# Seven products for eight in a dense layer's second matmul, and fewer GpSimd operations in the routing

## Chip, cores and metric

The kernel runs on one core of a Trainium2 chip, in one launch. The metric is the device time of one execution in microseconds. TensorE multiplies into PSUM, VectorE (DVE), ScalarE (ACT) and GpSimd (POOL) work elementwise, SyncE (SP) issues most DMAs.

## What is computed

Three layers follow each other on 3072 tokens of 384 values: an attention with a state that is updated token by token (4 batches, 8 heads, 768 steps, 48 values), a mixture of 8 experts of which each token takes the likeliest one, and a dense layer with ELU. The last two matter here:

```python
def _moe_ref(x, expert_emb, tau, w1, w2):          # x: (3072, 384), w1: (8, 384, 1024), w2: (8, 1024, 384)
    ...
    expert_idx = np.argmax(logits, axis=1)
    ...
    gate_w = probs[np.arange(N), expert_idx]
    for e in range(E):
        mask = expert_idx == e
        h = np.maximum(x[mask] @ w1[e], 0.0)
        out[mask] = gate_w[mask, None] * (h @ w2[e])

def _moe2_ref(x, w_in, w_out):                     # w_in: (384, 2048), w_out: (2048, 384)
    h = x @ w_in
    g = np.where(h > 0.0, h, np.exp(np.minimum(h, 0.0)) - 1.0)
    return g @ w_out
```

## The kernel before

Each float32 product of the last two layers is made of three float16 ones: an operand is scaled by SC = 1024 and split into a high and a low half, and high x high, high x low and low x high are added in PSUM. Making the halves takes one operation of ScalarE (the high half) and one of VectorE (the rest, scalar_tensor_tensor) for each tensor.

Four stages follow each other. **Attention** (to 299 us) isn't touched. **Routing** (`route`, to 342 us): the logits, the one-hot of each token's expert, its place in the order sorted by expert (`pos_f`), and from that `perm`, the token at each place. For this, VectorE compares the number of every lane with `pos_lo` (L1260, three thirds of 24 tiles, 128x1024 each), and TensorE multiplies these 0/1 matrices by `in_tile_hi` and `in_tile_lo`. As soon as `perm` is there, GpSimd gathers the 24 tiles of rows by indirect DMA (L943). Beside this the weights of expert 0 come in. `Weights` holds one list of pieces for each expert e: (e, 0..2) of w1, (e, 3..6) of w2, (e, 7) of w_in and (e, 8) of w_out for the dense layer. A piece is loaded by SyncE into one of three slots of `stage` (L914) once the piece three places ahead in the list is done; ScalarE makes its high half (L920), VectorE the low one (L935). For pieces 2 to 6 of expert 0 GpSimd makes the low half (L929), for which ScalarE scales the piece in place as well (L922).

**Experts** (`experts`, to 581.6 us): for each expert a group of 352 sorted columns, eight steps of a hidden chunk (L1403, nine matmuls) and its output two steps later (L1414, nine matmuls), then a tail of 64 columns, run once or more by a loop: 72 matmuls L1442 to the hidden layer, then 72 matmuls L1452. L1452 needs both halves of the hidden values, of which VectorE's L1563 makes the low one, after ScalarE's L1505 and L1506. In step m of expert e's group, ScalarE and VectorE also split piece (e + 1, m), in step 7 both (e + 1, 7) and (e + 1, 8); behind step 7 come the copies of the group's output (L1499 on ScalarE, L1556 on VectorE), then the tail. All engines but TensorE work strictly in the order of the program. Expert 0's group also turns the gathered rows (L1383), which VectorE and ScalarE gate first.

**Dense** (`dense`, to 958.1 us): 6 blocks of 512 tokens, 16 chunks f of 128 hidden values. A hidden chunk takes nine matmuls of 512 columns (L1621), ScalarE copies it from PSUM (L1677), VectorE takes the minimum with zero (L1706), ScalarE the exponential (L1679), VectorE the value (L1709), ScalarE the high half (L1687), VectorE the low one (L1716). The product with w_out is twelve matmuls of 384 columns (L1638), four groups of 128 tokens by three, two chunks behind the hidden one. The order on TensorE is hidden(f + 2), output(f). At a block's end the four banks are copied to rows (L1693 on ScalarE, L1721 on VectorE) and sent to the tokens' places by GpSimd with an indirect DMA for each 128 tokens (L1736).

## Time and profile before

| | us |
|---|---|
| median of 3 runs (968.0 to 969.57) | 969.1 |
| profiled execution | 969.15 |
| its span | 967.2 |
| TensorE (PE) busy | 882.9 (91%) |
| VectorE busy | 570.6 (59%) |
| ScalarE busy | 563.5 (58%) |
| GpSimd busy | 265.7 (27%) |

Busy shares are averages over the four stages. The table of stages, and in it what TensorE lacks to full, tells where an instruction less is time less. The chain of waits tells what ended last; matmuls are pipelined, so the time of a run of matmuls divided by their number is the pitch, while the duration of one matmul (some 0.3 us) isn't.

### The profile page before, as it was taken

What the parts mean: (1) busy time and instruction counts of PE and PEld (TensorE: products, weight loads), DVE (VectorE), ACT (ScalarE), POOL (GpSimd) and SP (SyncE); (2) the same over time, 40 slices, a digit from 0 to 9 for tenths busy, and PEclk for the clock granted to TensorE, in tenths of its full rate; (3) what the DMA queues carried; (4) which work ended last, traced back from release to release, by engine and by line L of the source; (5) the groups of instructions that cost most, each with busy time, mean ns of one, the idle gap of its engine ahead of it and who ended that gap; (6) DMA issues with size and microseconds to landing.
All of it is one profiled execution on the core that took longest, in us unless ns stands there. A gap on an engine that the chain in (4) does not pass through costs nothing.

```text
span 967.2 us, 27558 instructions
## 1 busy us (share of the span) xinstructions
PE 882.9 (91%) x11625; PEld 601.4 (62%) x11625; DVE 570.6 (59%) x985; ACT 563.5 (58%) x1072; POOL 265.7 (27%) x329
## 2 busy tenths in 40 slices
PE   2899989998887479999999999999999999999995
...
GB/s 322 26 136 154 142 129 128 136 129 125 73 25 103 100 207 197 161 137 150 144 152 157 22 2 1 1 4 30 1 34 1 1 33 0 33 0 0 34 1 33
DMA packets 38687, 78.81 MB, mean 81 GB/s; under 512 B 4392, under 2 KB 27056, under 8 KB 38576
## 3 DMA queue, kind: packets, MB, share of 16 engines
...
q0 software_dynamic: 3072, 9.44, 2.9%
...
q14 instruction: 25, 0.20, 0.1%
...
## 4 chain that ended last, share of the span: by engine, by line
PE 57%; POOL 3%; ACT 3%; DVE 3%; issue 2%; DMA 0%; DVEq 0%; ACTq 0%; POOLq 0%
PE bank L1638 18%; PE bank L1621 18%; PE bank L1403 8%; PE bank L1414 8%; POOL rows_or_y L943 3%; PE bank L1452 2%; PE bank L1442 1%; ACT o_rows L1693 1%; DVE in_lane L1260 1%; PE bank L1088 1%; DMA rows_or_y<-x_rows,perm 0%; PE bank L1102 0%; DVE t_lo L1563 0%; POOL out L1736 0%; ACT t_hi L1505 0%
## 5 line engine op out<-in xcount | busy, mean ns | idle before, releaser
L1621 PE MATMUL bank<-rows_or_y,wd 128*128 128x512 f16 (+1 forms) x864 | 201.7, 379 | 1.3 <-DVE rows_or_y L1566 1.3
L1638 PE MATMUL bank<-wd,gd_hi 128*128 128x384 f16 x768 | 187.4, 326 | 1.3 <-DVE gd_lo L1716 0.7
L1736 POOL DMA_INDIRECT out<-o_rows,dest x24 | 25.5, 1062 | 550.9 <-POOLq L1745 497.4
L1621 PEld LDWEIGHTS bank<-rows_or_y,wd 128*128 128x128 f16 x864 | 84.4, 98 | 93.3 <-DVE rows_or_y L1566 1.4
L1638 PE MATMUL bank<-wd,gd_lo 128*128 128x384 f16 x384 | 125.2, 326 | 0.0
L1638 PEld LDWEIGHTS bank<-wd,gd_hi 128*128 128x128 f16 x768 | 74.6, 98 | 62.7 <-DVE gd_lo L1716 3.5
L694 DVE CAST_PREDICATED merge<-pair_mask,bankA 128x512 f16<-128x512 uint16 x120 | 85.1, 709 | 38.1 <-PE bankA L397 37.5
L1709 DVE SCALAR_TENSOR_TENSOR gd<-hd_exp,hd 128x512 f32<-128x512 f32 x96 | 66.5, 693 | 66.8 <-ACT hd_exp L1679 66.8
L1716 DVE SCALAR_TENSOR_TENSOR gd_lo<-gd,gd_hi 128x512 f16<-128x512 f32 x96 | 66.5, 692 | 64.4 <-ACT gd_hi L1687 64.4
L1687 ACT ACTIVATE gd_hi<-gd 128x512 f16<-128x512 f32 x96 | 60.5, 630 | 69.1 <-DVE gd L1709 69.0
L1677 ACT ACTIVATE hd<-bank 128x512 f32<-128x512 f32 x96 | 57.2, 596 | 70.6 <-PE bank L1621 70.5
L1403 PE MATMUL bank<-xs_t,we 128*128 x576 | 95.7, 315 | 1.5 <-DVE xs_t L1521 1.4
L1414 PE MATMUL bank<-h_hi,we 128*128 128x352 f16 x384 | 93.9, 313 | 0.0
L1679 ACT ACTIVATE hd_exp<-hd_neg 128x512 f32<-128x512 f32 x96 | 60.4, 629 | 47.9 <-DVE hd_neg L1706 47.9
L574 ACT CAST y_inv<-bankA 128x512 f16<-128x512 f32 x120 | 70.8, 590 | 22.2 <-PE bankA L419 20.4
L1706 DVE TENSOR_SCALAR hd_neg<-hd 128x512 f32<-128x512 f32 x96 | 41.0, 427 | 65.7 <-ACT hd L1677 65.6
L570 ACT CAST x_inv<-bankA 128x512 f16<-128x512 f32 x96 | 56.3, 587 | 39.6 <-PE bankA L408 39.3
L1403 PEld LDWEIGHTS bank<-xs_t,we 128*128 128x128 f16 x576 | 56.4, 98 | 30.8 <-issue 2.1
L935 DVE SCALAR_TENSOR_TENSOR we<-stage,we 128x768 f16<-128x768 f32 (+1 forms) x51 | 54.9, 1077 | 9.1 <-ACT we L920 9.1
L1414 PE MATMUL bank<-h_lo,we 128*128 128x352 f16 x192 | 60.0, 312 | 0.0
L1543 DVE TENSOR_TENSOR h_lo<-h,h_hi 128x352 f16<-128x352 f32 x64 | 33.5, 523 | 44.1 <-ACT h L1487 44.1
L397 PE MATMUL bankA<-x_inv,bt_hi 128*128 128x64 f16 x960 | 49.4, 194 | 9.1 <-DVE merge L694 2.9
...
## 6 DMA issues: line engine op xcount, KB each, us to landing
...
stage<-in_moe_w SPq DMA_DIRECT2D x32, 384.0 KB, 3.6
k_tok<-in_k_pad SPq DMA_DIRECT2D x24, 384.0 KB, 4.4
...
stage<-in_moe_w_in SPq DMA_DIRECT2D x8, 384.0 KB, 3.6
```

What stands on the lines that cost most here:

```text
L570: nc.scalar.copy(half_cols(x_inv[:, it.b], i, False), as_blocks(x_bank[:, :], i)).then_inc(s_x[i], 1)
L574: nc.scalar.copy(half_cols(y_inv[:, it.b], i, True), as_blocks(y_bank[:, :], i)).then_inc(s_yv[i], 1)
L694: nc.vector.copy_predicated(half_cols(merge[:, i], i, False), pair_mask[:, i, :].rearrange("p (n b) -> p n b", b=2 << i).unsqueeze(1) .to_ ...
L1403: last = nc.tensor.matmul(h_bank[m % 2][:, 0:GROUP], we1[:, par, a, c, P * m:P * m + P], xs[b][:, c, :], start=c == a == b == 0, stop=c == ...
L1414: last = nc.tensor.matmul(y_bank[c][:, 0:GROUP], we2[:, par, a, m, P * c:P * c + P], (h_lo if b else h_hi)[:, m % 4, :], start=m == a == b ...
L1621: last = nc.tensor.matmul(h_bank[f % 4][:, :], wd1[:, a, c, P * f:P * f + P], y_t[:, b, c, bass.ds(blk * NB, NB)], start=c == a == b == 0, ...
L1638: last = nc.tensor.matmul(o_bank[s][:, 0:DM], (g_lo if a else g_hi)[:, f % 4, P * s:P * s + P], wd2[:, b, f, :], start=f == a == b == 0, s ...
L1677: nc.scalar.activation(h[:, f % 4], h_bank[f % 4][:, :], ACT.Copy, scale=1 / SC / SC).then_inc(s_h, 1)
L1679: nc.scalar.activation(h_exp[:, f % 4], h_neg[:, f % 4], ACT.Exp).then_inc(s_exp, 1)
L1687: nc.scalar.activation(g_hi[:, f % 4], g_32[:, f % 4], ACT.Copy, scale=SC).then_inc(s_gh, 1)
L1709: nc.vector.scalar_tensor_tensor(out=g_32[:, f % 4], in0=h_exp[:, f % 4], scalar=-1.0, in1=h[:, f % 4], op0=ALU.add, op1=ALU.max).then_inc ...
L1716: nc.vector.scalar_tensor_tensor(out=g_lo[:, f % 4], in0=g_32[:, f % 4], scalar=SC, in1=g_hi[:, f % 4], op0=ALU.mult, op1=ALU.subtract).th ...
```

## The change

In the dense layer two chunks of hidden values (a pair p) and two halves of 128 tokens form a 2 x 2 block matrix A, two chunks of w_out and its two halves of 192 columns (HD) a matrix B. Their product is made of seven block products in place of eight: A11 B11, A12 B21, A22 T4, S3 T3, S1 T1, S2 T2 and S4 B22, where the S are sums of A's blocks and the T sums of B's. The blocks are of 256 tokens (12 blocks, NB = 256, 8 pairs each). Each of the seven is three matmuls of 192 columns, accumulated over the pairs in four banks; the hidden pair is 18 matmuls of 256 columns. TensorE's order is hidden(p + 4), output(p). VectorE makes five sums of the values and, at a block's end, seven combining steps from the banks; ScalarE copies the first product. The relu of -h on ScalarE takes the place of VectorE's minimum. GpSimd sends two tiles of rows a block.

The T are made in the experts' stage: for each expert GpSimd makes four subtractions of 192 columns from piece (e, 8) (`Weights.add`), ScalarE and VectorE split their results (`sums_high`, `sums_low`), behind step 7 of the group. Pieces (e, 7) and (e, 8) are now split in step 7 of expert e itself, not of expert e - 1, and stand behind (e + 1, 6) in the list. In the routing, GpSimd makes the low halves of pieces 2 to 4 alone; 5 and 6 go to VectorE at the start of the experts' stage, where (0, 7) and (0, 8) were. `in_tile_hi` is made by VectorE behind the first third of the lane comparisons, and the comparisons' inputs are float32. `y_t` and `x_t` share one buffer, shifted by 416 columns, and `wd2` lies over the gathered rows. The core of the diff:

```diff
+    def turn(self, e, j):
+
+        if j < 7:
+            return j if e == 0 else NPC * e + j - 2
+        return NPC * e + j + 7 if e < E_N - 1 else NPC * e + j
...
-                [self.wd2[:, a, 2 * e:2 * e + 2, :] for a in range(2)])
+        return (slot[:, 0:3 * HD].rearrange("p (k d) -> p k d", k=3),
+                [self.wd2[:, e, a, 0:3, :] for a in range(2)])
 
     def by_gpsimd(self, e, j):
 
-        return e == 0 and 2 <= j < 7
+        return e == 0 and 2 <= j < 5
...
+    def add(self, pool, e):
+
+        self.staged(pool, e, 8)
+        need(pool, self.s_sl, e)
+        b = self.slot(e, 8)[:, 0:4 * HD].rearrange("p (k d) -> p k d", k=4)
+        t = self.sums
+        for k, x, y in ((0, b[:, 3], b[:, 2]), (2, b[:, 1], b[:, 3]), (1, b[:, 1], t[:, 0]), (3, b[:, 0], t[:, 1])):
+            if k in (1, 3):
+                pool.wait_ge(self.s_sum, 4 * e + k)
+            self.nc.gpsimd.tensor_tensor(t[:, k], x, y, ALU.subtract).then_inc(self.s_sum, 1)
+
+    def sums_high(self, act, e):
+
+        act.wait_ge(self.s_sum, 4 * e + 4)
+        self.nc.scalar.activation(self.wd2[:, e, 0, 3:7, :], self.sums[:], ACT.Copy, scale=SC).then_inc(self.s_sh, 1)
+
+    def sums_low(self, dve, e):
+
+        dve.wait_ge(self.s_sh, e + 1)
+        self.nc.vector.scalar_tensor_tensor(out=self.wd2[:, e, 1, 3:7, :], in0=self.sums[:], scalar=SC,
+                                            in1=self.wd2[:, e, 0, 3:7, :], op0=ALU.mult,
+                                            op1=ALU.subtract).then_inc(self.s_sl, 1)
...
-    lanes = sb("lanes", [P, P], F16)
+    lanes = sb("lanes", [P, P])
...
-    pos_lo = sb("pos_lo", [P, NT], F16)
+    pos_lo = sb("pos_lo", [P, NT])
...
-        for j in range(2, 6):
+        nc.gpsimd.tensor_copy(not_after[:], not_upto[:]).then_inc(s_pc, 1)
+
+        for j in range(2, 5):
             weights.low_by_gpsimd(pool, j)
-
-        pool.wait_ge(s_pl, 1)
-        nc.gpsimd.tensor_tensor(in_tile_hi[:], in_tile[:], id_hi[:].unsqueeze(2).to_broadcast([P, NT, NT]),
-                                ALU.mult).then_inc(s_ids[0], 1)
-        weights.low_by_gpsimd(pool, 6)
...
-        weights.high(act, 0, 7)
-        weights.high(act, 0, 8)
...
+            if part == 0:
+                dve.wait_ge(s_pl, 1)
+                nc.vector.tensor_tensor(in_tile_hi[:], in_tile[:], over(id_hi[:], NT), ALU.mult).then_inc(s_ids[0], 1)
...
-        return [] if e == E_N else [m] if m < FC - 1 else [m, NPC - 1]
+        if m < FC - 1:
+            return [(e + 1, m)] if e + 1 < E_N else []
+        return [(e, 7), (e, 8)]
...
+        for e in range(E_N):
+            weights.add(pool, e)
...
+                if e == 0 and m == 4:
+                    weights.ready(pe, 0, 6)
...
+            weights.sums_high(act, e)
...
-        weights.low(dve, 0, 7)
-        weights.low(dve, 0, 8)
+        weights.low(dve, 0, 5)
+        weights.low(dve, 0, 6)
...
+            weights.sums_low(dve, e)
...
-    NB = 4 * P
+def dense(nc, ctx, sems, pers, weights, out):
+
+    perm, wd1, wd2, dest, y_t = (pers[n] for n in ("perm", "wd1", "wd2", "dest", "y_t"))
+    NB = 2 * P
     BLOCKS = NTOK // NB
-    LAG = 2
+    PAIRS = FC2 // 2
+    LAG = 4
+    FINAL_LAG = 6
+    RING = PAIRS
...
-    h = sb("hd", [P, 4, NB])
-    h_neg = sb("hd_neg", [P, 4, NB])
-    h_exp = sb("hd_exp", [P, 4, NB])
-    g_32 = sb("gd", [P, 4, NB])
-    g_hi = sb("gd_hi", [P, 4, NB], F16)
-    g_lo = sb("gd_lo", [P, 4, NB], F16)
-    o_rows = sb("o_rows", [P, 4, DM])
+    h = sb("hd", [P, 2, 2 * NB])
+    h_neg = sb("hd_neg", [P, 2, 2 * NB])
+    h_exp = sb("hd_exp", [P, 2, 2 * NB])
+    g_32 = sb("gd", [P, 2, 4, P])
+    g_sum = sb("gd_sums", [P, 2, 5, P])
+    g_hi = sb("gd_hi", [P, RING, 7, P], F16)
+    g_lo = sb("gd_lo", [P, RING, 7, P], F16)
+    first = sb("od_first", [P, HD])
+    upper = sb("od_upper", [P, 3, HD])
+    o_rows = sb("o_rows", [P, 2, DM])
...
+    A12, A22, A11, S3, S1, S2, S4 = range(7)
+    B21, B22, B11, T1, T2, T3, T4 = range(7)
+    PRODUCTS = [(A11, B11, 0, 0), (A12, B21, 0, 1), (A22, T4, 1, 0),
+                (S3, T3, 2, 1), (S1, T1, 1, 1), (S2, T2, 2, 0), (S4, B22, 3, 0)]
+    FREE_AFTER = {0: 2, 1: 6, 2: 3, 3: 7}
+    STARTS = {0: 0, 1: 2, 2: 3, 3: 6}
+    STOPS = {0: 1, 1: 4, 2: 5, 3: 6}
...
     def tensor(pe):
-        def hidden(blk, f):
-            k = blk * FC2 + f
-            need(pe, s_h, k - 3)
-            for c in range(DC):
+        def hidden(blk, p):
+            k = blk * PAIRS + p
+            need(pe, s_h, 2 * k - 6)
+            for j in range(2):
+                f = 2 * p + j
+                for c in range(DC):
+                    for a, b in ((0, 0), (0, 1), (1, 0)):
+                        last = nc.tensor.matmul(h_bank[p % 4][:, NB * j:NB * j + NB], wd1[:, a, c, P * f:P * f + P],
+                                                y_t[:, b, c, bass.ds(blk * NB, NB)], start=c == a == b == 0,
+                                                stop=c == DC - 1 and a == 1)
+            last.then_inc(s_hp, 1)
+
+        def output(blk, p):
+            k = blk * PAIRS + p
+            for i, (left, right, to, half) in enumerate(PRODUCTS):
+                if i in (0, 3):
+                    pe.wait_ge(s_gl, 2 * k + (1 if i == 0 else 2))
+                if p == 0 and i == STARTS[to] and follows(blk):
+                    if to == 0:
+                        pe.wait_ge(s_of, blk)
+                    pe.wait_ge(s_oc, 7 * blk - 7 + FREE_AFTER[to])
                 for a, b in ((0, 0), (0, 1), (1, 0)):
-                    last = nc.tensor.matmul(h_bank[f % 4][:, :], wd1[:, a, c, P * f:P * f + P],
-                                            y_t[:, b, c, bass.ds(blk * NB, NB)], start=c == a == b == 0,
-                                            stop=c == DC - 1 and a == 1)
-            last.then_inc(s_hp, 1)
-
-        def output(blk, f):
-            if f == 0:
-                need(pe, s_oa, blk)
-                need(pe, s_od, blk)
-            pe.wait_ge(s_gl, blk * FC2 + f + 1)
-            for s in range(4):
-                last = add_to_rows(f, s)
-            if f == FC2 - 1:
+                    last = nc.tensor.matmul(o_bank[to][:, HD * half:HD * half + HD], (g_lo if a else g_hi)[:, p, left, :],
+                                            wd2[:, p, b, right, :], start=p == a == b == 0 and i == STARTS[to],
+                                            stop=p == PAIRS - 1 and a == 1 and i == STOPS[to], skip_group_check=True)
+            if p == PAIRS - 1:
                 last.then_inc(s_op, 1)
...
+            for p in range(PAIRS):
+                hidden(blk + (p + LAG) // PAIRS, (p + LAG) % PAIRS)
+                output(blk, p)
...
-            for f in range(FC2 - 4):
-                hidden(blk, f + LAG)
-                output(blk, f)
-            hidden(blk, FC2 - 2)
-            hidden(blk, FC2 - 1)
-            output(blk, FC2 - 4)
-            output(blk, FC2 - 3)
-            for s in range(4):
-                for f in range(FC2 - 2, FC2):
-                    if s == 0:
-                        pe.wait_ge(s_gl, blk * FC2 + f + 1)
-                    last = add_to_rows(f, s)
-                last.then_inc(s_op, 1)
+            ahead = LAG
+            for p in range(PAIRS):
+                while ahead < min(PAIRS, FINAL_LAG + p + 1, LAG + 2 * p + 2):
+                    hidden(blk, ahead)
+                    ahead += 1
+                output(blk, p)
...
+        def expand(blk, p):
+            k = blk * PAIRS + p
+            act.wait_ge(s_hp, k + 1)
+            nc.scalar.activation(h_neg[:, p % 2], h_bank[p % 4][:, :], ACT.Relu, scale=-1 / SC / SC).then_inc(s_h, 1)
+            need(act, s_g, 5 * k - 9)
+            nc.scalar.activation(h[:, p % 2], h_bank[p % 4][:, :], ACT.Copy, scale=1 / SC / SC).then_inc(s_h, 1)
+            act.wait_ge(s_h, 2 * k + 1)
+            nc.scalar.activation(h_exp[:, p % 2], h_neg[:, p % 2], ACT.Exp, scale=-1.0).then_inc(s_exp, 1)
+
+        def highs(blk, p):
+            k = blk * PAIRS + p
+            act.wait_ge(s_g, 5 * k + 1)
+            nc.scalar.activation(g_hi[:, p, 0:3], g_32[:, p % 2, 0:3], ACT.Copy, scale=SC).then_inc(s_gh, 1)
+            act.wait_ge(s_g, 5 * k + 5)
+            nc.scalar.activation(g_hi[:, p, 3:7], g_sum[:, p % 2, 1:5], ACT.Copy, scale=SC).then_inc(s_gh, 1)
+
+        def take_first(done):
+            act.wait_ge(s_op, done)
+            need(act, s_oc, 7 * done - 7)
+            nc.scalar.activation(first[:], o_bank[0][:, 0:HD], ACT.Copy, scale=1 / SC / SC).then_inc(s_of, 1)
...
+        def values(blk, p):
+            k = blk * PAIRS + p
+            g, t = g_32[:, p % 2], g_sum[:, p % 2]
+            dve.wait_ge(s_exp, k + 1)
+            need(dve, s_gl, 2 * k - 2)
+            nc.vector.scalar_tensor_tensor(out=g.rearrange("p q n -> p (q n)"), in0=h_exp[:, p % 2], scalar=-1.0,
+                                           in1=h[:, p % 2], op0=ALU.add, op1=ALU.max).then_inc(s_g, 1)
+            dve.wait_ge(s_g, 5 * k + 1)
+            nc.vector.tensor_tensor(t[:, 0:2], g[:, 0:4:2], g[:, 1:4:2], ALU.subtract).then_inc(s_g, 1)
+            nc.vector.tensor_tensor(t[:, 2], g[:, 3], g[:, 1], ALU.add).then_inc(s_g, 1)
+            dve.wait_ge(s_g, 5 * k + 2)
+            nc.vector.tensor_tensor(t[:, 3], g[:, 1], t[:, 1], ALU.subtract).then_inc(s_g, 1)
+            nc.vector.tensor_tensor(t[:, 4], t[:, 0], t[:, 1], ALU.add).then_inc(s_g, 1)
+
+        def lows(blk, p):
+            k = blk * PAIRS + p
+            for i, (lo, src) in enumerate(((slice(0, 3), g_32[:, p % 2, 0:3]), (slice(3, 7), g_sum[:, p % 2, 1:5]))):
+                dve.wait_ge(s_gh, 2 * k + i + 1)
+                nc.vector.scalar_tensor_tensor(out=g_lo[:, p, lo], in0=src, scalar=SC, in1=g_hi[:, p, lo],
+                                               op0=ALU.mult, op1=ALU.subtract).then_inc(s_gl, 1)
+
+        def combine(done):
+            def step(n, to, bank, half, plus, after):
+                dve.wait_ge(s_oc, 7 * done - 7 + after) if after else None
+                nc.vector.scalar_tensor_tensor(out=to, in0=o_bank[bank][:, HD * half:HD * half + HD], scalar=1 / SC / SC,
+                                               in1=plus, op0=ALU.mult, op1=ALU.add).then_inc(s_oc, 1)
+
+            dve.wait_ge(s_of, done)
+            need(dve, s_out, (done - 1) * 32)
+            u = [upper[:, i] for i in range(3)]
+            step(1, u[0], 2, 0, first[:], 0)
+            step(2, o_rows[:, 0, 0:HD], 0, 1, first[:], 0)
+            step(3, u[1], 2, 1, u[0], 1)
+            step(4, u[2], 1, 1, u[0], 0)
+            step(5, o_rows[:, 1, HD:DM], 1, 1, u[1], 3)
+            step(6, o_rows[:, 1, 0:HD], 1, 0, u[1], 0)
+            step(7, o_rows[:, 0, HD:DM], 3, 0, u[2], 4)
...
+            for p in range(PAIRS):
+                if p == LAG - 1 and follows(blk):
+                    combine(blk)
+                values(blk, p)
+                if p or follows(blk):
+                    lows(blk if p else blk - 1, (p - 1) % PAIRS)
         over_blocks(dve, body)
         body(BLOCKS - 1)
-        dve.wait_ge(s_out, (BLOCKS - 1) * 64)
-        for s in (1, 3):
-            dve.wait_ge(s_op, BLOCKS + s)
-            store(s).then_inc(s_od, 1)
+        lows(BLOCKS - 1, PAIRS - 1)
+        combine(BLOCKS)
...
+        def send_block(done):
+            need(pool, s_out, (done - 1) * 32)
+            nc.gpsimd.tensor_copy(dest[:], perm[:, bass.ds(done * 2 - 2, 2)]).then_inc(s_place, 1)
+            pool.wait_ge(s_place, 2 * done - 1)
+            pool.wait_ge(s_oc, 7 * done)
+
+            pool.sem_inc(s_place, 1)
+            for s in range(2):
+                nc.gpsimd.indirect_dma_start(
+                    out=out, out_offset=bass.IndirectOffsetOnAxis(ap=dest[:, s:s + 1], axis=0),
+                    in_=o_rows[:, s, :], in_offset=None).then_inc(s_out, 16)
```

## Rows read from the trace of the kernel before

**Rows 1.** Busy time by stage: columns are named in the first line.
```profile
core 0: us, PE busy (x) PEld busy (x) DVE busy (x) ACT busy (x) POOL busy (x), PEclk, DMA share, GB/s
...
384.30:581.60 197.30, 193.89 (x2376) 140.51 (x2376) 105.50 (x160) 113.47 (x235) 0.00 (x0) 1.00 0.39 117
581.60:958.10 376.50, 375.06 (x2016) 196.58 (x2016) 176.44 (x295) 184.75 (x305) 24.32 (x27) 1.00 0.03 11
```

**Rows 2.** The chain of waits: start us, us, what; an expert, dense chunks, block border.
```profile
430.23 4.03 PE bank L1414 x27
436.61 2.26 PE bank L1452 x72
...
589.81 1.94 PE bank L1621 x9
591.75 1.95 PE bank L1638 x12
...
650.21 2.12 PE bank L1638 x12
```

**Rows 3.** Groups of instructions by form: shapes, count | busy us, mean ns | idle before.
```profile
L1687 ACT ACTIVATE gd_hi<-gd 128x512 f16<-128x512 f32 x96 | 60.5, 630 | 69.1 <-DVE gd L1709 69.0
...
L1452 PEld LDWEIGHTS bank<-t_hi,we 128*128 128x128 f16 x480 | 21.7, 98 | 3.3 <-issue 3.3
...
L1563 DVE TENSOR_TENSOR t_lo<-t,t_hi 128x256 f16<-128x256 f32 x20 | 8.5, 425 | 11.6 <-ACT t L1506 11.5
...
L1566 DVE SCALAR_TENSOR_TENSOR rows_or_y<-bank,rows_or_y 128x192 f32 x10 | 3.6, 360 | 22.3 <-ACT rows_or_y L1508 22.3
...
L289 POOL TENSOR_TENSOR norm<-norm 128x32 f32<-128x32 f32 x5 | 1.3, 252 | 9.9 <-DVE norm L665 9.7
...
L1236 DVE SCALAR_TENSOR_TENSOR cand<-shifted,eidx 128x128 f32<-128x128 f32 x1 | 0.3, 291 | 0.0
```

**Rows 4.** VectorE in order of time at a block border.
```profile
648.04 0.69 DVE L1709 SCALAR_TENSOR_TENSOR gd<-hd_exp,hd 128x512 f32<-128x512 f32 x1 [0.69 <-ACT hd_exp L1679]
648.65 0.55 DVE L1721 TENSOR_SCALAR o_rows<-bank 128x384 f32<-128x384 f32 x1
```

**Rows 5.** The chain of waits at the very end: start us, us, what.
```profile
955.73 0.74 issue
...
960.28 0.96 POOL out L1736
```

**Rows 6.** VectorE and GpSimd in order of time, in the routing.
```profile
324.62 1.47 DVE L1235 TENSOR_TENSOR shifted<-lg,mx 128x64 f32<-128x64 f32 x1
326.12 0.23 DVE L1236 SCALAR_TENSOR_TENSOR cand<-shifted,eidx 128x64 f32<-128x64 f32 x1
...
324.37 1.64 POOL L929 TENSOR_TENSOR we<-stage,we 128x768 f16<-128x768 f32 x1 [3.41 <-ACT stage L922]
...
331.69 2.62 POOL L929 TENSOR_TENSOR we<-stage,we 128x768 f16<-128x768 f32 x1
```

**Rows 7.** The lane comparisons' line: durations in ns, min/median/max.
```profile
L1260 DVE TENSOR_TENSOR in_lane<-lanes,pos_lo x3: 1212/2183/2659, 330.6 to 335.3; 128x1024 f16<-128x1024 f16 x3
```

**Rows 8.** The engines in order of time around an expert's last step and tail.
```profile
427.46 0.37 SPq L914 DMA_DIRECT2D stage<-in_moe_w_out  x1
...
430.97 1.58 ACT L920 ACTIVATE wd<-stage 128x768 f16<-128x768 f32 x2
...
431.11 0.53 DVE L1543 TENSOR_TENSOR h_lo<-h,h_hi 128x352 f16<-128x352 f32 x1 [1.00 <-ACT h L1487]
431.84 1.83 DVE L935 SCALAR_TENSOR_TENSOR wd<-stage,wd 128x768 f16<-128x768 f32 x2 [0.20 <-ACT wd L920]
434.12 1.43 DVE L1556 SCALAR_TENSOR_TENSOR rows_or_y<-bank,rows_or_y 128x352 f32 x3 [0.45 <-ACT rows_or_y L1499]
...
436.61 0.19 PE L1452 MATMUL bank<-t_hi,we 128*128 128x64 f16 x1 [0.25 <-DVE t_lo L1563]
```

**Rows 9.** DMA issues: KB each, median us to landing.
```profile
stage<-in_moe_w_out SPq DMA_DIRECT2D x8, 384.0 KB, 3.2
```

**Rows 10.** VectorE at the end of expert 0's group, in order of time.
```profile
382.46 1.38 DVE L1556 SCALAR_TENSOR_TENSOR rows_or_y<-bank,rows_or_y 128x352 f32 x3
```

More of the change, by code:

```diff
@@ L931, in low @@
     def low(self, dve, e, j):
-        dve.wait_ge(self.s_hi, e * NPC + j + 1)
+        dve.wait_ge(self.s_hi, self.turn(e, j) + 1)
         src, dst = self.split(e, j)
@@ L1035, in half_of_tile @@
         gr, j = t // GT, t % GT
-        return x_t[:, gr % 2, part, :, P * j:P * j + P]
+        return xy[:, part, :, GT * P * (gr % 2) + P * j:GT * P * (gr % 2) + P * j + P]
     def sync(sp):
-        for j in range(NPC):
-            weights.load(sp, 0, j)
+        for j in range(7):
+            weights.load(sp, 0, j, (0, j - NSLOT) if j >= NSLOT else None)
     def gpsimd(pool):
@@ L1099, in logits @@
             rows = slice(LW * (gr % 4), LW * (gr % 4) + LW)
+            cols = slice(GT * P * (gr % 2), GT * P * (gr % 2) + GT * P)
             for c in range(DC):
                 for part in range(2):
-                    last = nc.tensor.matmul(lt_bank[gr // 4][rows, :], en_t[:, c, :], x_t[:, gr % 2, part, c, :],
+                    last = nc.tensor.matmul(lt_bank[gr // 4][rows, :], en_t[:, c, :], xy[:, part, c, cols],
                                             start=c == part == 0, stop=c == DC - 1 and part == 1)
@@ L1362, in pieces_with @@
     def pieces_with(e, m):
-        return [] if e == E_N else [m] if m < FC - 1 else [m, NPC - 1]
+        if m < FC - 1:
+            return [(e + 1, m)] if e + 1 < E_N else []
+        return [(e, 7), (e, 8)]
     def sync(sp):
-        for q in range(NPC, E_N * NPC):
-            weights.load(sp, q // NPC, q % NPC)
+        order = [(0, j) for j in range(7)] + [pair for e in range(E_N) for m in range(FC) for pair in pieces_with(e, m)]
+        for q in range(7, len(order)):
+            weights.load(sp, *order[q], order[q - NSLOT])
     def gpsimd(pool):
@@ L1494, in group @@
                         high_tile(t)
-                for j in pieces_with(e + 1, m):
-                    weights.high(act, e + 1, j)
+                for pair in pieces_with(e, m):
+                    weights.high(act, *pair)
+            weights.sums_high(act, e)
             for c in range(DC):
@@ L1550, in group @@
                         low_tile(t)
-                for j in pieces_with(e + 1, m):
-                    weights.low(dve, e + 1, j)
+                for pair in pieces_with(e, m):
+                    weights.low(dve, *pair)
+            weights.sums_low(dve, e)
             cols = bass.ds(col, GROUP)
@@ L1722, in vector @@
+        def body(blk):
+            for p in range(PAIRS):
+                if p == LAG - 1 and follows(blk):
+                    combine(blk)
+                values(blk, p)
+                if p or follows(blk):
+                    lows(blk if p else blk - 1, (p - 1) % PAIRS)
         over_blocks(dve, body)
         body(BLOCKS - 1)
-        dve.wait_ge(s_out, (BLOCKS - 1) * 64)
-        for s in (1, 3):
-            dve.wait_ge(s_op, BLOCKS + s)
-            store(s).then_inc(s_od, 1)
+        lows(BLOCKS - 1, PAIRS - 1)
```

188 lines of the change are left out of this document (67 added, 121 removed).

## Prediction

> **What bounds the kernel now.** I read the table of stages first [rows 1]. In the experts' stage TensorE is busy 193.89 of 197.3 us, in the dense stage 375.06 of 376.5 us; VectorE and ScalarE are busy about half of the time there. So in six tenths of the span a TensorE instruction less is time less, and work on the other engines is free until it makes TensorE wait. Then the chain of waits [rows 2]: in the dense stage it is nothing but groups of nine L1621 (1.94 us) and twelve L1638 (1.95 us), with a restart of 2.12 us behind the stores of each block; in the experts' stage it is matmuls too, except that the tail's second half (L1452) starts when L1563 is done. Ahead of both lies the routing, in which TensorE mostly waits: the chain runs there through VectorE (L1260), then through the row gathers. The profiled execution took 969.15 us, 1.95 us more than its span of 967.2, and the median of the runs is 969.1, so I work against 969.15.
>
> **Dense stage, TensorE.** The pitch of a matmul follows from the chain [rows 2]: 4.03/27 = 149.3 ns at 352 columns, 1.94/9 = 215.6 at 512, 1.95/12 = 162.5 at 384, 2.26/72 = 31.4 at 64. From 352 to 512 that is 0.414 ns a column, or 2.4 GHz, the higher of the two levels; the granted clock is 1.00 in the whole stage [rows 1]. The new widths lie between known ones. From 352 columns down at that slope I get 149.3 - 160 x 0.416 = 82.7 ns for 192 and 109.3 for 256; on the straight line from 64 to 352 they are 83.8 and 110.0. The first product keeps its columns in twice as many instructions: 864 x 215.6 = 186.3 us becomes 12 blocks x 8 pairs x 18 = 1728 x 109.3 = 188.9. The second one loses an eighth of its columns: 1152 x 162.5 = 187.2 becomes 12 x 8 x 21 = 2016 x 82.7 = 166.7. Together 355.6 (359.0 by the other line) against 373.5 before. The stage lasted 376.4, so 2.9 us were waits, 0.4 at each of five block borders and the rest at the start and the end. Eleven borders now: the four output banks are freed one after the other, while TensorE has a hidden pair (18 x 109.3 = 2.0 us) and six products' matmuls between them, so most of that is covered; I take 0.2 a border, 2.2, and leave nothing for the rest. 376.4 becomes 357.8: **-18.6 us**, between -22 (no wait at all, and 2.4 less for the ends) and -13 (the other line and 0.4 a border).
>
> **Is the cover there?** A pair now lasts 1.97 + 1.74 = 3.70 us on TensorE. VectorE: 0.69 for the value itself at 512 elements [rows 4]; the first sum, 256 elements, 0.43 as L1563; three sums of 128 at 0.29 as L1236 [rows 3]; the low halves 0.69 for 512 and about 0.56 for 384. That is 3.24 us in durations. Back to back a duration overlaps the next by about 0.08 (0.69 begins at 648.04, the next at 648.65 [rows 4]), so some 2.8. The seven combining steps of a block, at 0.36 each (L1566, 192 elements from PSUM), are 2.5 us, 0.3 a pair. VectorE: 3.1 of 3.70, at most 3.56. ScalarE: four operations of 512 elements at 0.63 at most (L1687) and one of 384, some 0.52 [rows 3], are 3.0 in durations; the copy of the first product adds 0.04 a pair. Neither is the bound. The chain of one pair (expand 1.8, values 1.8, high halves behind the next pair's expand, low halves behind the next pair's values) is some 9 us, and TensorE runs four pairs, 14 us, ahead. ScalarE's relu takes the place of VectorE's L1706: hidden.
>
> **The end.** Before, four sends leave GpSimd 1.27 us apart while the last rows are still being made, the last at 960.28, 2.2 us after TensorE's last work, where the dense stage ends at 958.1 [rows 1, 5]. Now everything comes after it: copy of the first product 0.4 (its size costs 0.36 on VectorE), seven combining steps 2.1, GpSimd's start-up of 0.74 (the "issue" row), a send, the next 1.27 later: 4.5 us. **+2.3 us** (+1.5 to +3).
>
> **Routing.** One of VectorE's operations with two SBUF inputs, L1235 with 64 elements, took 1.47 us beside L929, where L1236 behind it, of the same size, took 0.23; it ended with GpSimd's operation, 326.09 against 326.01 [rows 6]. The piece in question (j = 5) leaves GpSimd: -1.2. L1260's three took between 1.21 and 2.66 us [rows 7], 5.9 together; two of them lay beside GpSimd, and L929, 1.64 us by itself, took 2.62 there [rows 6]. In single precision the same lines cost about what 1024 elements cost at VectorE's slope (0.69 at 512, 0.43 at 256: 1.04 ns an element), 1.2; in_tile_hi on VectorE adds 0.7: 3 x 1.15 + 0.7 = 4.2 against 5.9. The type itself buys nothing that I can see, as 1.21 is no faster than one element at a time; the absence of GpSimd does. -1.7. Both lie on the path, and the gathers behind them start that much earlier: **-3.0 us** (0 if the gathers are held otherwise, -4). Not loading (0, 7) and (0, 8) here costs nothing: nobody waits for them before the dense stage.
> What the rows show, that the two engines take turns by whole instructions, the Trainium skill states in "SBUF — State Buffer", section "SBUF: two separate sides": an exclusive lock for a whole instruction between GpSimd and a VectorE operation with two SBUF inputs. The trace agrees, with 1.47 in place of 0.23.
>
> **Experts' stage: the change pays back.** Each expert gets four GpSimd subtractions of 192 elements, and behind them one ScalarE and one VectorE operation of 768, placed ahead of the copies that the tail waits for. I follow one of them [rows 8]. The piece (e, 8) is issued at 427.46 and lands 3.2 later [rows 9], 430.65. A subtraction lies between 0.25 us (32 elements, L289 [rows 3]) and 1.64 (768, L929 [rows 6]), on the line between them at 0.55. Three VectorE operations with two SBUF inputs are due in the same stretch (L1543 at 431.11, L935 at 431.84 and behind it). Taking turns, with 0.1 gained at each hand-over: subtraction to 431.2, L1543 to 431.6, subtraction 432.05, L935 432.9, subtraction 433.35, L935 434.0, subtraction 434.45. Then ScalarE's operation (0.85, two such took 1.58) from 434.5; VectorE's (0.96) to 436.35; the three L1556 at 0.45; L1563 to about 438.1; TensorE starts L1452 at 438.2 in place of 436.61. That is 1.6 us of idle TensorE, with nothing behind it that gives it back. Without turns the last subtraction ends at 432.9, the copies start when they did, and 0.1 is left. Six experts at 1.6 make 9.6. Expert 0 has VectorE without a gap at its end (L1556 at 382.46 had nothing to wait for [rows 10]): 0.96 for the added operation, less 0.2 for the narrower (e, 8), and 0.5 for a turn, 1.3. Expert 7 has its pieces early, since no weights of a next expert come between: 0.2. **+11.1 us** (1.5 to 17: 0.1 and 2.5 for the six).
>
> **Sum.** -18.6 + 2.3 - 3.0 + 11.1 = -8.2: 969.15 - 8.2 = **961 us**.
>
> **Rivals.** (a) The subtractions cost nothing: GpSimd and VectorE don't meet, or the pieces land earlier. 961 - 9.6 = 951. For it: single-precision operations were seen blocked only in the routing; against it: L1235 is exactly such an operation.
> (b) VectorE becomes the bound in the dense stage. Its durations alone make 3.24 + 7 x 0.36 / 8 = 3.56 us a pair; if nothing overlaps and each of six waits in a pair costs 0.065, it is 3.95 in place of 3.70, and 96 x 0.25 = 24 us are lost: **985, slower**. It decides from 3.79 on, where 96 x 0.085 eats the 8.2. Against it: the overlap at 648.65 [rows 4], and L1236 starts 0.03 behind L1235, on which it waits [rows 6].
> (c) A weight load shows 98 ns [rows 3], more than the 82.7 of a product's matmul; were it the floor, 2016 x 15.3 = 31 us would be lost: **992, slower**. It decides from 87 ns. Against it: 72 matmuls of 64 columns, each with a load of 98 ns, took 2.26 us, 31.4 apart [rows 2].
> The Trainium skill, "TensorE: Matmul & The Clock Gate", section "LDWEIGHTS (loading the stationary operand)", puts a load of 128 columns at P / 1.2, an estimated 107 ns; taken as a floor that would lose 2016 x 24 = 49 us. The 31.4 ns speak against it as a floor.
> (d) The routing gives nothing back because the gathers' landings, not their start, set expert 0: 964, inside the forecast's range.
>
> **How the numbers follow.** Forecast, 955 to 966: 0.50. (a), 947 to 955: 0.24. Later subtractions or more waits at the borders, yet faster, 966 to 967.2: 0.08; within 0.2% of 969.15, that is 967.2 to 971.1, about what a measurement of this kernel can tell: 0.07. (b) 0.07 and (c) 0.04. So faster 0.82, same 0.07, slower 0.11. Range: 949 leaves 0.06 below (part of (a)), 969 about 0.14 above.
>
> **What would show it.** Dense: a period of 3.70 us a pair, 29.6 to 29.9 a block, L1638's successor at 83 ns. If VectorE's waits there vanish and TensorE's grow, (b). Routing: L1260's successor below 1.3 us each, first gather near 334.8. Experts: TensorE idle ahead of L1452's successor 1.7 to 1.9 us in experts 1 to 6 in place of 0.25; if it stays at 0.3, (a). The end: 4.5 us from the last matmul to the last send. The forecast is wrong if any of these differs by more than its bounds.

## The result, and the profile after

The changed kernel takes 963.0 us (median of five runs) against 968.7 us beside it: ratio 0.9932, interval 0.9911 to 0.9953. That is faster, by 5.7 us between the medians, where the forecast was 8.2. A sixth run of it, 1449 us at a granted clock of 0.563, isn't used. Its profiled execution took 965.66 us, 1.76 more than its span of 963.9. The table of stages after, to be held against [rows 1] (its stretches begin 0.2 to 0.3 us ahead of the events that the next table is cut at):

```profile
core 0: us, PE busy (x) PEld busy (x) DVE busy (x) ACT busy (x) POOL busy (x), PEclk, DMA share, GB/s
301.38:336.10 34.72, 24.27 (x177) 15.96 (x177) 27.95 (x63) 22.15 (x43) 8.85 (x22) 0.84 0.34 108
336.10:384.63 48.53, 37.90 (x336) 26.87 (x336) 41.32 (x80) 29.79 (x64) 32.51 (x29) 0.86 0.63 191
384.63:596.93 212.30, 197.95 (x2376) 143.55 (x2376) 114.40 (x170) 116.74 (x242) 23.72 (x29) 0.98 0.38 111
596.90:952.30 355.40, 355.13 (x3743) 334.74 (x3744) 288.86 (x750) 247.92 (x491) 30.50 (x33) 1.00 0.03 13
```

The stages are cut at the same events in every kernel below: the routing's first transpose, the first gather, the second half of expert 0's tail, the first and the last dense matmul's start, the last send. In us:

| profiled kernel | route | expert 0 | experts 1 to 7 | dense | end |
|---|---|---|---|---|---|
| before | 37.86 | 46.54 | 197.33 | 376.04 | 2.59 |
| changed | 34.72 | 48.53 | 212.30 | 355.14 | 4.67 |
| difference | -3.1 | +2.0 | +15.0 | -20.9 | +2.1 |

With +1.7 in the attention, whose code is the same (299.9 before, 295.4 to 304.3 in the kernels below, so scatter), and -0.2 outside the span, this is the -3.5 us between the two profiled executions, within rounding. TensorE is busy 355.13 of 355.40 us in the dense stage and only 197.95 of 212.30 in experts 1 to 7: the dense gain is whole, and most of it is given back one stage earlier. Where, the waits between the first gather and the dense stage tell (TensorE's before the change, TensorE's after, ScalarE's after; us in total, times, longest):

```profile
PE bank L1452 <- DVE t_lo L1563: 2.3, 10, 0.3
...
PE bank L1496 <- DVE t_lo L1609: 15.0, 10, 2.7
...
ACT rows_or_wd L974 <- POOL weight_sums L969: 15.5, 7, 3.0
```

L1496 is the tail's second half, L1452 before. ScalarE's `sums_high` (L974) waits for GpSimd's subtractions and stands ahead of the copies of the group's output and of all of the tail. Expert 4, GpSimd, ScalarE, VectorE and TensorE in order of time (it answers to [rows 8]):

```profile
490.83 2.02 POOL L969 TENSOR_TENSOR weight_sums<-stage 128x192 f32<-128x192 f32 x2 [24.53 <-DMA stage<-in_moe_w_out]
492.81 1.77 POOL L969 TENSOR_TENSOR weight_sums<-stage,weight_sums 128x192 f32<-128x192 f32 x2
...
494.62 0.84 ACT L974 ACTIVATE rows_or_wd<-weight_sums 128x768 f16<-128x768 f32 x1 [2.74 <-POOL weight_sums L969]
495.37 1.15 ACT L1544 ACTIVATE x_or_y<-bank 128x352 f32 x3
...
495.49 0.96 DVE L979 SCALAR_TENSOR_TENSOR rows_or_wd<-weight_sums,rows_or_wd 128x768 f16<-128x768 f32 x1 [2.03 <-ACT rows_or_wd L974]
496.37 1.38 DVE L1602 SCALAR_TENSOR_TENSOR x_or_y<-bank,x_or_y 128x352 f32 x3
497.67 0.75 DVE L1609 TENSOR_TENSOR t_lo<-t,t_hi 128x256 f16<-128x256 f32 x2
...
498.23 0.19 PE L1496 MATMUL bank<-t_hi,we 128*128 128x64 f16 x1 [2.32 <-DVE t_lo L1609]
```

Read it from the bottom: TensorE waits 2.32 us for L1609, that for L1602 and `sums_low`, those for `sums_high`, that for four subtractions which began only when their piece had landed. In each of experts 0 to 6 the second half starts 3.64 us after the last subtraction ends. Before each second half the starts of two matmuls are 2.10, 2.06, 1.22, 2.94, 2.52, 1.90 and 2.94 us apart in experts 0 to 6, in place of 0.40 to 0.50.

Behind three of these waits something stands that the kernel before did not have. TensorE's granted clock (the first number behind POOL's) around experts 1, 4 and 6:

```profile
412.00:416.00 4.00, 3.28 (x75) 3.02 (x76) 0.91 (x3) 0.34 (x2) 0.00 (x0) 0.77 0.43 132
497.50:501.50 4.00, 3.27 (x74) 3.12 (x75) 0.92 (x3) 0.19 (x2) 0.00 (x0) 0.75 0.46 131
555.50:562.00 6.50, 5.88 (x144) 5.86 (x144) 1.90 (x5) 1.01 (x4) 1.71 (x4) 0.74 0.01 3
```

The clock went from 2.4 to 1.2 GHz for part of each stretch; at [rows 1] it is 1.00 in the whole stage.

### The profile page after: what moved, and what is told of

It reads as the page before. It is cut to its first block and busy times, and to the rows that moved or that the text cites. A ratio compares the mean times of both kernels' runs of the same rounds, so it can differ in the third digit from the quotient of the medians.

```text
span 963.9 us, 32828 instructions
## 1 busy us (share of the span) xinstructions
PE 867.0 (90%) x13353; PEld 743.5 (77%) x13353; DVE 693.7 (72%) x1457; ACT 627.8 (65%) x1265; POOL 291.9 (30%) x364
## 5 line engine op out<-in xcount | busy, mean ns | idle before, releaser
L1685 PE MATMUL bank<-x_or_y,wd 128*128 (+1 forms) x1728 | 203.4, 273 | 1.3 <-DVE x_or_y L1612 1.3
L1685 PEld LDWEIGHTS bank<-x_or_y,wd 128*128 128x128 f16 x1728 | 167.6, 98 | 19.0 <-DVE x_or_y L1612 1.4
L1700 PE MATMUL bank<-rows_or_wd,gd_hi 128*128 128x192 f16 x1344 | 173.9, 246 | 0.0
L1700 PE MATMUL bank<-rows_or_wd,gd_lo 128*128 128x192 f16 x672 | 165.3, 246 | 0.0
L1700 PEld LDWEIGHTS bank<-rows_or_wd,gd_hi 128*128 128x128 f16 x1344 | 121.8, 98 | 2.8
L1730 ACT ACTIVATE hd_neg<-bank 128x512 f32<-128x512 f32 x96 | 57.3, 597 | 95.6 <-PE bank L1685 95.5
L1445 PE MATMUL bank<-x_or_y,we 128*128 x576 | 97.6, 320 | 1.4 <-DVE x_or_y L1566 1.4
L1766 DVE SCALAR_TENSOR_TENSOR gd<-hd_exp,hd 128x512 f32<-128x512 f32 x96 | 66.3, 691 | 44.4 <-ACT hd_exp L1734 42.4
L1700 PEld LDWEIGHTS bank<-rows_or_wd,gd_lo 128*128 128x128 f16 x672 | 65.8, 98 | 0.0
L1779 DVE SCALAR_TENSOR_TENSOR gd_lo<-gd_sums,gd_hi 128x512 f16<-128x512 f32 x96 | 65.7, 685 | 0.0
L1741 ACT ACTIVATE gd_hi<-gd_sums 128x512 f16<-128x512 f32 x96 | 60.2, 628 | 3.9 <-DVE gd_sums L1773 3.8
```

What stands on the lines that cost most here:

```text
L1445: last = nc.tensor.matmul(h_bank[m % 2][:, 0:GROUP], we1[:, par, a, c, P * m:P * m + P], xs[b][:, c, :], start=c == a == b == 0, stop=c == ...
L1685: last = nc.tensor.matmul(h_bank[p % 4][:, NB * j:NB * j + NB], wd1[:, a, c, P * f:P * f + P], y_t[:, b, c, bass.ds(blk * NB, NB)], start= ...
L1700: last = nc.tensor.matmul(o_bank[to][:, HD * half:HD * half + HD], (g_lo if a else g_hi)[:, p, left, :], wd2[:, p, b, right, :], start=p = ...
L1730: nc.scalar.activation(h_neg[:, p % 2], h_bank[p % 4][:, :], ACT.Relu, scale=-1 / SC / SC).then_inc(s_h, 1)
L1741: nc.scalar.activation(g_hi[:, p, 3:7], g_sum[:, p % 2, 1:5], ACT.Copy, scale=SC).then_inc(s_gh, 1)
L1766: nc.vector.scalar_tensor_tensor(out=g.rearrange("p q n -> p (q n)"), in0=h_exp[:, p % 2], scalar=-1.0, in1=h[:, p % 2], op0=ALU.add, op1= ...
```

## Experiments

Theory A, the forecast's: the subtractions end late, and what stands behind them makes TensorE wait. Its rivals: the added operations as such cost the time; or the half clock does. The stages of all kernels, with the times (a single run where no interval is given) and the number of half-clock stretches in experts 0 to 7:

| kernel | us | ratio to before | route | expert 0 | 1 to 7 | dense | half clock |
|---|---|---|---|---|---|---|---|
| no_sums | 943.8 | 0.9717 to 0.9795 | 35.45 | 44.93 | 197.04 | 355.14 | 0 |
| no_subtractions | 946.6 | 0.9752 to 0.9827 | 34.72 | 46.20 | 197.03 | 355.14 | 0 |
| sums_later | 943.9 | 0.9708 to 0.9784 | 34.72 | 46.25 | 197.22 | 355.12 | 0 |
| early_piece | 947.1 | 0.9731 to 0.9832 | 34.71 | 47.87 | 197.28 | 355.12 | 0 |
| filled_waits | 951.1 | 0.9800 to 0.9889 | 34.72 | 46.80 | 204.21 | 355.11 | 0 |
| late_scalar | 978.8 | 1.0051 to 1.0110 | 34.78 | 51.03 | 223.83 | 355.13 | 6 |
| late_scalar_filled | 970.0 | 0.9972 to 1.0021 | 34.73 | 49.61 | 215.82 | 355.15 | 0 |
| lanes_half | 962.4 | | 34.73 | 48.44 | 208.06 | 355.14 | 1 |
| gpsimd_beside | 967.0 | | 38.87 | 48.45 | 210.09 | 355.14 | 2 |
| one_more_on_vector | 959.8 | | 34.78 | 47.18 | 208.03 | 359.67 | 1 |
| two_more_on_vector | 1019.4 | | 34.86 | 48.87 | 208.42 | 416.09 | 1 |

### Which part of the sums costs

`no_sums` makes none of the sums of weights (zeros once); `no_subtractions` leaves out GpSimd's four subtractions alone. The edit of the second:

```diff
-        for e in range(E_N):
-            weights.add(pool, e)
+        nc.gpsimd.memset(weights.sums[:], 0.0).then_inc(weights.s_sum, 4 * E_N)
```

> The changed kernel without the four subtractions of each expert and without their two halves on ScalarE and VectorE; GpSimd fills these four blocks of the weights once with zeros instead, so the dense output is not the reference's. Theory A (the experts' stage loses its 15 us to this work at the end of each group: 12.4 us of longer waits ahead of the tail's second half, some 4 us of a halved clock behind them): the waits are 0.25 us again, the stage 197 to 199 us, the time 946 to 949. Rival B (the loss comes with the new order of the pieces or the shared buffers): the stage stays above 205 us, the time at 957 or more.

> The two halves stay in their place on ScalarE and VectorE, but GpSimd makes no subtractions (the sums are set to zero once, so the output is not the reference's). If the price is the wait for GpSimd and the turns with it (theory A as predicted), only expert 0 pays, 0.9 us: waits ahead of the tail's second half of 0.2 to 0.5 us in experts 1 to 6, time 947 to 950. Rival C (the two added operations cost by themselves, 0.85 + 0.96 us ahead of the tail): 1.5 us or more at each expert, 957 to 961.

With no subtractions the stage of experts 1 to 7 is 197.03 us, as before the change, though ScalarE's and VectorE's operations of 768 are all there. So these cost nothing in experts 1 to 7. In expert 0 they cost 0.8 us: the gap ahead of its second half is 1.20 us, and 0.44 in `no_sums`. (The stage itself differs by 1.3, but it starts with the first gather, which came 0.7 us later in `no_sums`.) All of the rest hangs on the subtractions. Both times lie below what was expected, by 2.2 and 0.4 us from the near end; the kernel before took 966.9 us beside them, also 2.2 less than the 969.1 of its first runs.

### Same work, other place

`sums_later` computes everything, but splits expert e's sums at the start of expert e + 1's group, not between its group and its tail. ScalarE's side (VectorE's is the same):

```diff
         def group(e, col):
+            if e:
+                weights.sums_high(act, e - 1)
             for m in range(FC):
...
-            weights.sums_high(act, e)
+            if e == E_N - 1:
+                weights.sums_high(act, e)
```

> Everything is computed, but the two halves of expert e's sums stand at the start of group e + 1, behind the tail, where ScalarE and VectorE wait for TensorE anyway; those of expert 7 stay. GpSimd still subtracts beside VectorE. Theory A: nobody waits for GpSimd any more, the turns only cost a part of L1588's slack: waits of 0.3 us, time 947 to 951, faster than both kernels. If the turns alone hold TensorE up (rival D), 954 to 960.

943.9 us, the lowest median of a kernel that computes everything and 3.1 us below the expected range, and the waits ahead of the second halves are back at those of the kernel before:

```profile
PE bank L1496 <- DVE t_lo L1615: 2.3, 10, 0.3
```

The subtractions still last 0.59 to 1.3 us here, so they still take turns with VectorE. The turns cost nothing once nobody waits behind them.

`early_piece` also computes everything, leaves the sums where they are, and fetches the piece that they read two places earlier in experts 0 to 6 (`turn` follows suit). That piece is then split in step 6, and piece (e + 1, 6) in step 7 in its place:

```diff
-            return [(e + 1, m)] if e + 1 < E_N else []
-        return [(e, 7), (e, 8)]
+            return ([(e, 8)] if m == 6 else [(e + 1, m)]) if e + 1 < E_N else []
+        return [(e + 1, 6), (e, 7)] if e + 1 < E_N else [(e, 7), (e, 8)]
```

> The changed kernel, everything computed, but in experts 0 to 6 the second dense weight's piece (j = 8), which the subtractions read, is fetched two places earlier, ahead of the next expert's piece 6 and of piece 7, some 3 us earlier. If the tail waits come from the landing of that piece and the chain behind it, each second half starts 1 to 2.5 us sooner, the waits fall to the 1.2 us that expert 3 already shows or below, no half-clock stretch is left, and the experts' stage takes 198 to 205 us instead of 212.3: 948 to 956 us. If they come from GpSimd's turns with VectorE, wherever the subtractions stand, the stage stays above 208 us.

Expert 4 of it, the subtractions and ScalarE behind them in order of time:

```profile
477.55 1.88 POOL L969 TENSOR_TENSOR weight_sums<-stage 128x192 f32<-128x192 f32 x2 [23.33 <-DMA stage<-in_moe_w_out]
479.40 1.42 POOL L969 TENSOR_TENSOR weight_sums<-stage,weight_sums 128x192 f32<-128x192 f32 x2
...
483.45 0.84 ACT L974 ACTIVATE rows_or_wd<-weight_sums 128x768 f16<-128x768 f32 x1
```

Each pair still takes 1.4 to 1.9 us, but ends 2.6 us before ScalarE wants it, and the gaps of experts 1 to 6 are 0.40 to 0.44 us again. The landing of one piece decides. Time and stage, 947.1 and 197.3 us, lie just below the ranges expected, 948 to 956 and 198 to 205. The intervals of the two remedies overlap; which is better is open. Expert 0 keeps a gap of 1.40 us here and of 1.20 in `no_subtractions`; over the 0.44 of `no_sums` that is 1.0 and 0.8, about VectorE's added operation (0.96, less the 0.2 of the narrower piece), as forecast.

### The half clock

`filled_waits` is the changed kernel with 40 matmuls of 64 columns, which nobody reads, between the two halves of each tail in experts 0 to 6:

```diff
+            for _ in range(40 if e < E_N - 1 else 0):
+                nc.tensor.matmul(h_bank[0][:, 0:TAIL], we1[:, par, 0, 0, 0:P], xs[0][:, 0, :], start=True, stop=True)
             pe.wait_ge(s_tyl, g + 1)
```

> The changed kernel with 40 more matmuls of 64 columns (1.26 us, results unused) between the tail's two halves in experts 0 to 6, where TensorE waits 1 to 3 us. Theory E (the clock falls to its lower level because TensorE is idle there): the granted clock is 1.00 in the whole experts' stage; 4 us come back, and about 1.5 us are added where the wait is shorter than the filling: 960 to 962. Rival F (the three falls have nothing to do with the waits): the clock is below 1.00 in this stage as before, time 963 to 966.

No half-clock stretch, and 8.1 us less in experts 1 to 7, more than either expectation. But the pieces landed earlier in it: measured from VectorE's last low half of the group, its second halves began 6.2 us earlier, summed over experts 0 to 6. So this run doesn't tell the clock's price. The next two take the landing out: no subtractions, but ScalarE makes the high parts of the sums five times in experts 0 to 6, a wait of fixed length; the second of them adds 80 of the matmuls above.

```diff
         act.wait_ge(self.s_sum, 4 * e + 4)
+        for x in range(4 if e < E_N - 1 else 0):
+            self.nc.scalar.activation(self.wd2[:, e, 0, 3:7, :], self.sums[:], ACT.Copy, scale=SC).then_inc(self.s_x, 1)
+            act.wait_ge(self.s_x, 4 * e + x + 1)
```

> As no_subtractions (GpSimd makes no subtractions, the sums are zero, so the seven products are not the reference's), but ScalarE makes the high parts of the sums five times over in experts 0 to 6, so that every tail half waits. That takes the uncertain landing of the w_out piece out: each of seven tails should wait some 2.5 to 3 us, about as the longest waits in the changed kernel. Theory C (a wait of that length is followed by a stretch at 1.2 GHz that costs another 1.2 us or so): half-clock stretches behind several of the seven waits, none elsewhere in the experts' stage, and an experts' stage of 197 + 7 x 2.5 + some 4 to 8 = 218 to 222 us. Rival D (the half-clock stretches of the changed kernel were chance, or had to do with GpSimd): none, experts' stage about 214 to 215 us.

> As late_scalar, with 80 matmuls of 64 columns (31 ns each, 2.5 us) whose results nobody reads put where TensorE would wait, in experts 0 to 6. The waits on the other engines stay as they are, only TensorE does not idle in them. Theory C: no half-clock stretch in the experts' stage, which takes 214 to 216 us, 4 to 8 us less than late_scalar's. Rival D: the same experts' stage as late_scalar's within 1 us, and as many or few half-clock stretches.

The gaps of the first are 3.1 to 4.2 us. The granted clock behind those of experts 0, 1 and 2, without and then with the added matmuls:

```profile
389.00:395.00 6.00, 4.85 (x76) 4.41 (x77) 1.33 (x4) 0.87 (x3) 0.00 (x0) 0.51 0.32 90
421.00:427.00 6.00, 5.26 (x94) 4.24 (x95) 1.82 (x5) 2.09 (x5) 0.00 (x0) 1.00 0.29 90
450.00:456.00 6.00, 5.39 (x84) 4.80 (x85) 1.16 (x4) 0.58 (x3) 0.00 (x0) 0.72 0.24 85
```

```profile
383.00:389.00 6.00, 5.00 (x92) 4.07 (x93) 2.05 (x6) 2.08 (x6) 0.00 (x0) 1.00 0.32 90
412.00:418.00 6.00, 5.47 (x106) 4.40 (x103) 2.02 (x6) 2.09 (x6) 0.00 (x0) 1.00 0.28 93
441.00:447.00 6.00, 5.30 (x97) 4.22 (x94) 1.89 (x5) 2.08 (x5) 0.00 (x0) 1.00 0.28 90
```

Theory C holds: six of seven waits are followed by 1.2 GHz (in expert 0 the fall begins inside the wait), none where TensorE has work, and the stage of experts 1 to 7 is 8.0 us shorter for it. The kernel with 640 useless matmuls more is 8.7 us faster. The stage of `late_scalar`, 223.83 us, lies above the 218 to 222 expected.

The price of one stretch is larger than 8.0/6, because expert 6's tail runs twice and its second run takes the 80 matmuls too, with no long wait to fill: 7.39 us from one second half to the next, where `no_subtractions` has 5.23. The distances between second halves give it directly. Where the clock holds, the distance in `late_scalar` is that of `no_subtractions` plus what the gap grew by: 28.87 us behind expert 1, and 26.09 + 3.22 - 0.44 = 28.87. In the six with a stretch it is 9.5 us more in all, 0.9 to 2.7 each, some 1.6 on average.

The Trainium skill, "TensorE: Matmul & The Clock Gate", section "Part 1: The HAM clock gate (the "warmup" mystery)", gives the idle engine's clock as 1.2 GHz; the trace agrees with that level (0.51 in the first of these stretches), though at the same length of wait, 3.13 us, the clock fell behind expert 6's and not behind expert 1's.

### The routing's two halves

`lanes_half` has `lanes` and `pos_lo` in F16 again. `gpsimd_beside` is the changed kernel with three single-precision additions of 768 elements put on GpSimd:

```diff
+        def beside_vector(n):
+            pool.wait_ge(s_pc, 12 + n)
+            nc.gpsimd.tensor_tensor(beside[:], beside[:], beside[:], ALU.add).then_inc(s_pc, 1)
+
+        pool.wait_ge(s_l, 2)
+        beside_vector(1)
+        pool.wait_ge(s_pl, 1)
+        beside_vector(2)
+        beside_vector(3)
```

> The changed kernel with the lane numbers and lane positions in half precision again, as before the change; everything is computed. It undoes one half of the routing's part. If the gain of 3.1 us in the route came from single precision (VectorE's comparison freed of the turns with GpSimd), the first gather comes some 1.5 to 3 us later than 34.7 us after the routing's first transpose; if it came from GpSimd's fewer operations alone, as the forecast had it, the route stays at 34.7 us within 0.3, and the comparison stays near 0.22 us.

> The changed kernel with three single-precision additions of 768 elements on GpSimd, which nobody reads, put beside VectorE's work in the route, about where operations were taken away; everything is computed. With the lane numbers in single precision. If the two engines take turns whatever the type, VectorE's operations beside them grow to 1 to 1.5 us and the first gather comes 2 to 4 us later than 34.7 us; if single precision in VectorE's comparison keeps it out of the turns, the route stays at 34.7 us within 0.5.

The lane comparisons: of the changed kernel, of `lanes_half`, then of `gpsimd_beside` with the operation behind the first (groups by form; time order):

```profile
L1295 DVE TENSOR_TENSOR in_lane<-lanes,pos_lo 128x1024 f16<-128x1024 f32 x3 | 3.6, 1223 | 0.0
```

```profile
L1295 DVE TENSOR_TENSOR in_lane<-lanes,pos_lo 128x1024 f16<-128x1024 f16 x3 | 3.6, 1222 | 0.0
```

```profile
332.02 2.50 DVE L1307 TENSOR_TENSOR in_lane<-lanes,pos_lo 128x1024 f16<-128x1024 f32 x1
334.44 2.02 DVE L1311 TENSOR_TENSOR in_tile_hi<-in_tile,id_hi 128x576 f16<-128x576 f16 x1
...
331.97 3.87 POOL L1119 TENSOR_TENSOR beside<-beside 128x768 f32<-128x768 f32 x2 [4.57 <-DVE in_tile L1301]
```

1222 ns in half precision (the expectation's 0.22 us is a slip for that), 1223 in single: the type buys nothing, the route stays at 34.7 us. With GpSimd beside it the comparison takes 2.50 and `in_tile_hi` 2.02 in place of 0.75, and the route grows by 4.15 us; both are more than expected (1 to 1.5 us, and 2 to 4 us). The gain is GpSimd's absence. In the changed kernel the operation that had taken 1.47 us beside L929 [rows 6] takes 0.22, and VectorE's comparisons with `in_tile_hi` among them last 4.2 us in place of 5.9:

```profile
326.33 0.22 DVE L1270 TENSOR_TENSOR shifted<-lg,mx 128x64 f32<-128x64 f32 x1
```

### VectorE as the bound

One, then two more additions of 512 elements on VectorE in each of the 96 pairs, behind the sums:

```diff
+            for x in range(1):
+                nc.vector.tensor_tensor(extra[:, x], g.rearrange("p q n -> p (q n)"), g.rearrange("p q n -> p (q n)"), ALU.add)
```

> The changed kernel with one more single-precision addition of 512 elements on VectorE in each of the dense stage's 96 pairs, which nobody reads; everything is computed. VectorE goes from 3.0 to some 3.6 us of a pair's 3.70 us. If TensorE's matmuls bound the stage, it stays at 355 us within 4; if VectorE's chain bounds it already at this share, through the lag between sums and products, it grows by over 10 us.

> The same with two more additions in each pair: VectorE at 4.1 to 4.3 us of a pair, more than TensorE's 3.70. The rival of the forecast in which VectorE bounds the dense stage must then hold: 96 x 4.1 to 4.3 = 394 to 413 us for the stage in place of 355, some 1000 to 1020 us in all.

With one, the stage grows by 4.5 us; TensorE's waits in it, of one and then of two:

```profile
PE bank L1701 <- DVE o_rows L1788: 2.7, 2, 2.4
PE bank L1701 <- DVE gd_lo L1782: 1.2, 1, 1.2
```

```profile
PE bank L1701 <- DVE o_rows L1788: 31.8, 19, 5.6
PE bank L1701 <- DVE gd_lo L1782: 6.3, 11, 2.2
```

An addition took 0.68 us. The 4.5 us lie just outside the "within 4" expected, and far from the 10 of the other branch. With two the stage is 416.09/96 = 4.33 us a pair, 3 us above the 394 to 413 expected; VectorE is busy 402.7 of the last 412.1 us of it, and each block's border waits for the combining steps. TensorE's clock fell behind these waits too (0.95 over the stage), but VectorE sets the pace there. So rival (b) is a real mechanism, and this kernel stands one operation of 512 elements in front of it.

## Why the prediction was right, and where it was off

**Dense, -18.6; measured -20.9.** The pitches are right: 355.6 us of matmuls were worked out, 355.14 measured. The step that missed is "I take 0.2 a border, 2.2": the borders cost nothing, so the cover named there (a hidden pair and six products' matmuls) was whole. It first gives way in `one_more_on_vector`, with 2.7 us of waits for L1788. VectorE has a pair every 3.70 us (the value L1766 at two successive pairs, and a low half between):

```profile
627.33 0.69 DVE L1766 SCALAR_TENSOR_TENSOR gd<-hd_exp,hd 128x512 f32<-128x512 f32 x1 [0.87 <-ACT hd_exp L1734]
...
629.47 0.69 DVE L1779 SCALAR_TENSOR_TENSOR gd_lo<-gd_sums,gd_hi 128x512 f16<-128x512 f32 x1
631.03 0.69 DVE L1766 SCALAR_TENSOR_TENSOR gd<-hd_exp,hd 128x512 f32<-128x512 f32 x1 [0.87 <-ACT hd_exp L1734]
```

Its 288.86 us are 3.0 a pair where 3.1 was forecast. Rivals (b) and (c), VectorE and the weight load as a floor, fell: three matmuls of a product start in 0.25 us (629.19 to 629.44), a pitch of 83 ns, though each load still shows 98.

```profile
629.19 0.33 PE L1700 MATMUL bank<-rows_or_wd,gd_hi 128*128 128x192 f16 x2
629.36 0.25 PE L1700 MATMUL bank<-rows_or_wd,gd_lo 128*128 128x192 f16 x1
629.44 0.33 PE L1700 MATMUL bank<-rows_or_wd,gd_hi 128*128 128x192 f16 x2
...
L1700 PEld LDWEIGHTS bank<-rows_or_wd,gd_hi 128*128 128x128 f16 x1344 | 121.8, 98 | 2.8
```

**The end, +2.3; measured +2.1.** VectorE's combining steps and the last rows of the chain:

```profile
952.96 0.36 DVE L1785 SCALAR_TENSOR_TENSOR od_upper<-bank,od_first 128x192 f32<-128x192 f32 x1 [4.23 <-ACT od_first L1746]
...
954.02 0.88 DVE L1785 SCALAR_TENSOR_TENSOR o_rows<-bank,od_upper 128x192 f32<-128x192 f32 x3
```

```profile
954.95 0.76 issue
...
956.98 0.96 POOL out L1820
```

**Routing, -3.0; measured -3.1**, for the reason given, and `lanes_half` and `gpsimd_beside` show that it is the reason. Rival (d) fell.

**Experts, +11.1; measured +17.0.** The chain was followed rightly: from ScalarE's L974 to TensorE 3.7 us were forecast, 3.6 measured; a subtraction by itself took 0.59 (0.55 forecast), beside VectorE up to 1.3. Over 0.43, the gaps of experts 1 to 6 are 11.0 us (9.6 forecast) here and 9.3 in `lanes_half`; expert 0 cost 2.0, not 1.3 (its gap alone 1.6). The step that failed is "1.6 us of idle TensorE, with nothing behind it that gives it back": something behind it took more. The sum had no term for TensorE's clock. The waits themselves were a little longer and much less even than forecast: 1.7 to 1.9 us of idle were named for each of experts 1 to 6, and they are 1.9, 1.0, 2.7, 2.3, 1.7 and 2.7. From each second half to the next, the distance is that of `no_subtractions` plus what the gap grew by, to 0.01 us, in the four without a stretch; in the three with one it is 1.6, 1.6 and 0.9 us more. Those 4.1 us and the 11.0 of the gaps are the 15.0, within scatter. The profiled execution is also a dear one. The four other kernels with the sums in this place have 208.0 to 210.1 us for this stage, with one or two stretches, where this one has three, and the 2.7 us between 965.66 and the median may come from that; this was not tried. Rival (a) fell; its condition, "the pieces land earlier", is what `early_piece` makes true, at 947 us where 951 was worked out.

**The sum.** On the profiled executions the change is worth 3.5 us, not 8.2. The number came out inside the range partly by luck: the experts' stage cost 5.9 us more than forecast, 17.0 at the very end of its bounds (1.5 to 17), and the dense stage gained 2.3 us more, so that two misses of opposite sign met. The attention's scatter, 1.7 us here, is in the 3.5 too.

What stays open: which waits the clock answers. In the changed kernel a gap of 2.06 us had a half-clock stretch behind it (expert 1), one of 2.94 had none (expert 3).
